# Slot table of token ids and gates formed on chip by one-hot products, in place of record scatters and loads

**Profile.** How to read it: one execution, slowest core, us unless ns; L and a number is a source line. 1 busy time by engine, 2 the same in 40 slices (tenths; PEclk the granted TensorE clock), 3 DMA queues, 4 the chain that set the end, 5 groups by cost and what they waited for, 6 DMA issues and landing times.

```text
span 820.7 us, 15180 instructions
## 1 busy us (share of the span) xinstructions
PE 786.9 (96%) x5091; PEld 698.3 (85%) x5091; DVE 462.8 (56%) x813; ACT 436.3 (53%) x853; POOL 439.6 (54%) x437
## 2 busy tenths in 40 slices
PE   7998899999999999999999999959999999999995
PEld 6887798997889999788999968848888888888884
DVE  3589665674646667443666635624545455545453
ACT  3576655564665556466555434523554545545543
POOL 3589986796758889674788427840122112221221
PEclk9999999999999999999999999979999999999998
DMA  9984432122312142221224021535455455564452
GB/s 340 321 277 132 158 130 73 52 91 97 114 35 67 62 155 91 73 62 35 65 65 154 26 77 65 138 62 157 146 159 186 153 174 165 165 195 146 157 187 85
DMA packets 49164, 104.47 MB, mean 127 GB/s; under 512 B 7681, under 2 KB 8963, under 8 KB 48614
## 3 DMA queue, kind: packets, MB, share of 16 engines
q1 hardware_dynamic: 43734, 92.18, 35.0%
q0 software_dynamic: 4944, 10.96, 4.6%
q10 hardware_dynamic: 432, 0.63, 0.2%
HBM read 94.29 MB, written 11.97 MB: 129 GB/s over the span
## 4 chain that ended last, share of the span: by engine, by line
PE 83%; POOL 6%; ACT 2%; DMA 2%; DVE 2%; issue 2%; another core or an unknown queue 1%; POOLq 0%; SPq 0%; ACTq 0%; DVEq 0%
PE banks L1682 9%; PE banks L1683 9%; PE banks L1684 9%; PE banks L1744 6%; PE banks L1746 5%; PE banks L1745 5%; PE banks L1912 5%; PE banks L1914 5%; PE banks L1913 5%; PE banks L1666 5%; PE banks L1668 5%; PE banks L1667 5%; POOL AL L587 2%; PE banks L1781 2%
## 5 line engine op out<-in xcount | busy, mean ns | idle before, releaser
L1682 PE MATMUL banks<-BH,AH 128*128 128x384 f32 x504 | 170.6, 338 | 3.9 <-ACT p_m L1333 2.7
L1684 PE MATMUL banks<-BH,AL 128*128 128x384 f32 x504 | 168.5, 334 | 0.0
L1683 PE MATMUL banks<-BL,AH 128*128 128x384 f32 x504 | 168.5, 334 | 0.0
L1682 PEld LDWEIGHTS banks<-BH,AH 128*128 128x128 f32 x504 | 94.6, 188 | 11.3 <-issue 5.0
L587 POOL TENSOR_TENSOR AL<-s_ab,AH 128x1024 fp32r<-128x1024 f32 x36 | 88.6, 2462 | 25.0 <-ACT AH L1287 25.0
L1683 PEld LDWEIGHTS banks<-BL,AH 128*128 128x128 f32 x504 | 94.7, 188 | 0.1
L1684 PEld LDWEIGHTS banks<-BH,AL 128*128 128x128 f32 x504 | 94.6, 188 | 0.0
L1744 PE MATMUL banks<-dH,hidH 128*128 128x512 f32 x216 | 85.6, 396 | 1.7 <-DVE hv L927 0.9
L738 POOL DMA_INDIRECT out<-yo,rec_cur x24 | 23.1, 964 | 116.1 <-ACT yo L1533 113.6
L1746 PE MATMUL banks<-dH,hidL 128*128 128x512 f32 x216 | 84.3, 390 | 0.0
L1745 PE MATMUL banks<-dL,hidH 128*128 128x512 f32 x216 | 84.3, 390 | 0.0
(11 more groups left out here) (200 smaller groups left out, 1673.7 us busy)
## 6 DMA issues: line engine op xcount, KB each, us to landing
wraw<-w_moe SPq DMA_DIRECT2D x168, 256.0 KB, 2.7
wraw<-w_moe SPq DMA_DIRECT2D x36, 512.0 KB, 3.6
vr<-v_rows SPq DMA_DIRECT2D x15, 320.0 KB, 4.9
qt<-q_t SPq DMA_DIRECT2D x16, 288.0 KB, 5.4
kt<-k_t SPq DMA_DIRECT2D x15, 288.0 KB, 4.1
kr<-k_rows SPq DMA_DIRECT2D x16, 256.0 KB, 3.5
hid<-w_out_t SPq DMA_DIRECT2D x3, 1024.0 KB, 9.2
y_rows<-y_sb SPq DMA_DIRECT2D x4, 768.0 KB, 6.7
```

The source lines that it names most:

```text
L1682: mm(to, wh, bh, start=first and k == 0, stop=False, skip_group_check=True)
L1683: mm(to, wh, bl, start=False, stop=False, skip_group_check=True)
L1684: i = mm(to, wl, bh, start=False, stop=k == 1, skip_group_check=True)
```

**Old kernel.**

- median of 3 runs: 823.65 us
- the profiled execution's own time: 822.32 us
- its span in the profile: 820.7 us
- mean granted clock of TensorE: 0.989
- PE busy: 786.9 us, 96%
- DVE, ACT, POOL busy: 462.8, 436.3, 439.6 us
- packets under 512 B: 7,681 of 49,164
- q0 software_dynamic (POOL's queue): 4,944 packets, 10.96 MB

**Task.**

```python
def _moe2_ref(x, w_gate, w_output_gate, w1, w2):      # x: 2304 x 512
    logits = x @ w_gate                                # 8 experts
    e_idx = np.argmax(logits, axis=1)
    ...
    gate_w = probs[np.arange(N), e_idx]
    eom = 1.0 / (1.0 + np.exp(-(x @ w_output_gate)))
    for e in range(E):
        mask = e_idx == e
        h = np.maximum(x[mask] @ w1[e], 0.0)
        ye = h @ w2[e]
        out[mask] = gate_w[mask, None] * eom[mask, e, None] * ye
```

**Modification.** Slots are now compact: each expert starts at the block where the one before ended, so the table has at most 14 blocks, 42 columns (`NCOL`) of 112 slots. It is kept in SBUF (`tab_id`, `tab_gate`). VectorE works out each expert's first slot, then a one-hot of each token's column, which is multiplied by the two parts of the id (VectorE) and by three bf16 parts of the gate (POOL), and a one-hot of its row. TensorE sums the products over tokens: the ids of the first 12 tiles in `match_ids`, the rest in `match_rest`. The 18 scatters and the loads of records are gone; POOL copies the next block's columns instead. `tokens_first` waits for the whole table. The core of the diff:

```diff
-REGION = -(-TOK // SLOTS) * SLOTS
 MAXB = (TOK + EXPERTS * (SLOTS - 1)) // SLOTS
 PLAN = 16
-TABLE = EXPERTS * REGION + SLOTS
-PER_REGION = REGION // SLOTS
+NCOL = MAXB * GROUPS
+PARTS_ID, PARTS_GATE = 2, 3
+NPART = PARTS_ID + PARTS_GATE
+CENTRE = (GROUP - 1) / 2
...
@@ sync @@
-            sp.dma_start(table, c_pad).then_inc(s_pad, 16)
...
@@ gpsimd @@
+                nc.gpsimd.memset(tab_id[:, NCOL:], TOK).then_inc(s_tab, 1)
+                nc.gpsimd.memset(tab_gate[:, NCOL:], 0.0).then_inc(s_tab, 1)
...
-                nc.gpsimd.tensor_tensor(rec[:, :, 1].bitcast(F32), col[:, 4, :], col[:, 3, :], ALU.mult).then_inc(s_gates, 1)
-                pool.wait_ge(s_rank, 1)
-                nc.gpsimd.tensor_scalar(slot_i[:], col[:, 5, :], 1.0, None, ALU.add).then_inc(s_gates, 1)
-                pool.wait_ge(s_gates, EXPERTS + 3)
-            def scatter_records(tiles):
-                for t in tiles:
-                    pool.indirect_dma_start(
-                        out=table, out_offset=bass.IndirectOffsetOnAxis(ap=slot_i[:, t:t + 1], axis=0),
-                        in_=rec[:, t, :], in_offset=None,
-                        bounds_check=TABLE - 1, oob_is_err=False).then_inc(s_scat, 16)
+                nc.gpsimd.tensor_tensor(col[:, 6, :], col[:, 4, :], col[:, 3, :], ALU.mult).then_inc(s_gates, 1)
+            def gate_columns():
+                pool.wait_ge(s_recip, 1)
+                for i in range(PARTS_GATE):
+                    part_i, rest_i = gate_partB[:, :, i], col[:, 6 if i % 2 == 0 else 7, :]
+                    nc.gpsimd.tensor_copy(part_i, rest_i).then_inc(s_gcol, 1)
+                    if i < PARTS_GATE - 1:
+                        pool.wait_ge(s_gcol, 2 * i + 1)
+                        nc.gpsimd.tensor_tensor(col[:, 7 if i % 2 == 0 else 6, :], rest_i, part_i, ALU.subtract).then_inc(s_gcol, 1)
+                        pool.wait_ge(s_gcol, 2 * i + 2)
+                pool.wait_ge(s_gcol, 2 * PARTS_GATE - 1)
+                pool.wait_ge(s_match, 1)
+                for i in range(PARTS_GATE):
+                    nc.gpsimd.tensor_tensor(id_colB[:, :, PARTS_ID + i, :], in_colB[:],
+                                            gate_partB[:, :, i:i + 1].to_broadcast([P, TILES, NCOL]), ALU.mult).then_inc(s_gcol, 1)
             def gather_first(gs):
...
-            AT_F = {5: range(0, 1), 6: range(1, 3), 7: range(3, 5), 9: range(5, 6)}
...
+                    if last and f == 7:
+                        gate_columns()
                     if last and f == F1 - 4:
                         gather_first((0, 1))
                     if last and f == F1 - 3:
                         gather_first((2,))
-                    if last and f in AT_F:
-                        scatter_records(AT_F[f])
-            scatter_records(range(6, TILES))
-            def load_record(row):
-                pool.dma_start(rec_next[:], table[bass.ds(row, SLOTS), :].rearrange(
-                    "(p g) c -> p g c", g=GROUPS)).then_inc(s_rec, 16)
+            def next_record(j):
+                columns = bass.ds(j * GROUPS + GROUPS, GROUPS)
+                nc.gpsimd.tensor_copy(rec_next[:, :, 0], tab_id[:, columns]).then_inc(s_rec, 1)
+                nc.gpsimd.tensor_copy(rec_next[:, :, 1].bitcast(F32), tab_gate[:, columns]).then_inc(s_rec, 1)
             def gather(j):
-                pool.wait_ge(s_rec, j * 16 + 16)
+                pool.wait_ge(s_rec, j * 2 + 2)
                 if isinstance(j, int):
                     pool.wait_ge(s_xtr, j * KD + KD)
                 else:
             pool.wait_ge(s_plan, 1)
             nb = pool.value_load(nblocks[0:1, 0:1], min_val=1, max_val=MAXB)
-            row = pool.value_load(plan[0:1, 1, 1:2], min_val=0, max_val=EXPERTS * REGION)
-            pool.wait_ge(s_scat, 16 * TILES)
-            load_record(row)
-            pool.dma_start(rec_cur[:], table[0:SLOTS, :].rearrange("(p g) c -> p g c", g=GROUPS)).then_inc(s_rec0, 16)
+            pool.wait_ge(s_tab, 4)
+            next_record(0)
             pool.wait_ge(s_ylate, 16 * FRESH)
             gather(0)
             with pool.Fori(1, nb) as j:
-                row = pool.value_load(plan[0:1, 1, bass.ds(j + 1, 1)], min_val=0, max_val=EXPERTS * REGION)
                 scatter(j)
                 hold(pool, s_cur, j + 1)
-                load_record(row)
+                next_record(j)
                 gather(j)
             scatter(nb)
...
@@ vector @@
+                dve.wait_ge(s_lconst, 16 * 6)
+                counts = incl[:, :, TILES - 1].rearrange("p (o e) -> p o e", o=1).to_broadcast([P, EXPERTS, EXPERTS])
+                link(V.tensor_tensor(per_block[:], counts, counts_c[:, 0], ALU.is_gt))
+                link(V.tensor_reduce(firsts[:, 0, :], per_block[:].rearrange("p m e -> p e m"), AX.X, ALU.add))
+                link(V.tensor_tensor(per_block[:], firsts[:, 0:1, :].to_broadcast([P, EXPERTS, EXPERTS]), counts_c[:, 1], ALU.mult))
+                link(V.tensor_reduce(firsts[:, 1, :], per_block[:], AX.X, ALU.add))
                 link(V.tensor_tensor(work[:], incl[:], banks[:, COUNT, STARTS].rearrange("p (e t) -> p e t", e=EXPERTS), ALU.add))
+            def slots():
+                link(V.tensor_tensor(work[:], work[:], firsts[:, 1, :].rearrange("p (e o) -> p e o", o=1).to_broadcast(NTE), ALU.add))
                 link(V.tensor_tensor(work[:], work[:], onehotB[:], ALU.mult))
                 V.tensor_reduce(col[:, 5, :], work[:].rearrange(T_E), AX.X, ALU.add).then_inc(s_rank, 1)
             def slot_rows():
                 dve.wait_ge(s_rank, 1)
-                link(V.tensor_scalar(rowR[:], col[:, 5, :], 1.0 / GROUPS, ROUND, ALU.mult, ALU.add))
+                link(V.tensor_scalar(rowR[:], col[:, 5, :], 1.0 / GROUP, ROUND, ALU.mult, ALU.add))
+                link(V.tensor_scalar(quotB[:, :, 0], rowR[:], ROUND, float(NCOL), ALU.subtract, ALU.min))
+                link(V.scalar_tensor_tensor(out=restB[:, :, 0], in0=quotB[:, :, 0], scalar=-float(GROUP), in1=col[:, 5, :],
+                                            op0=ALU.mult, op1=ALU.add))
+            wide = [P, TILES, NCOL]
+            def slot_columns():
                 dve.wait_ge(s_small, 4)
-                link(V.tensor_scalar(quotB[:, :, 0], rowR[:], ROUND, 2.0 * GROUP, ALU.subtract, ALU.min))
-            def slot_columns():
-                wide = [P, TILES, GCOLS]
-                link(V.scalar_tensor_tensor(out=rest[:, :, 0], in0=quotB[:, :, 0], scalar=-float(GROUPS), in1=col[:, 5, :],
-                                            op0=ALU.mult, op1=ALU.add))
-                link(V.tensor_tensor(in_col[:], col_no[:].to_broadcast(wide), rest[:].to_broadcast(wide), ALU.is_equal))
-                for part_no in range(2):
-                    V.tensor_tensor(id_colB[:, :, part_no, :], in_col[:], id_parts[:, :, part_no:part_no + 1].to_broadcast(wide),
-                                    ALU.mult).then_inc(s_match, 1)
+                V.tensor_tensor(in_colB[:], col_no[:].to_broadcast(wide), quotB[:].to_broadcast(wide), ALU.is_equal).then_inc(s_match, 1)
+            def id_column(part_no):
+                dve.wait_ge(s_match, 1)
+                V.tensor_tensor(id_colB[:, :, part_no, :], in_colB[:], id_parts[:, :, part_no:part_no + 1].to_broadcast(wide),
+                                ALU.mult).then_inc(s_match, 1)
             def slot_match(third):
                 t = slice(third * THIRD, (third + 1) * THIRD)
                 V.tensor_tensor(in_rowB[:, t, :], row_noB[:].to_broadcast([P, THIRD, GROUP]),
-                                quotB[:, t, :].to_broadcast([P, THIRD, GROUP]), ALU.is_equal).then_inc(s_match, 1)
+                                restB[:, t, :].to_broadcast([P, THIRD, GROUP]), ALU.is_equal).then_inc(s_match, 1)
             def find_ids():
                 dve.wait_ge(s_idsum, 1)
                 ids = banks[0:GROUP, COUNT, IDS]
...
+            def gate_inverse():
+                dve.wait_ge(s_gates, EXPERTS + 2)
+                V.reciprocal(col[:, 6, :], col[:, 6, :]).then_inc(s_recip, 1)
+            def take_table():
+                dve.wait_ge(s_idsum, 2)
+                ids = banks[0:GROUP, COUNT, IDS]
+                link(V.tensor_copy(id_low[:], ids[:, NCOL:2 * NCOL]))
+                V.scalar_tensor_tensor(out=tab_id[:, 0:NCOL], in0=ids[:, 0:NCOL], scalar=float(P),
+                                       in1=id_low[:], op0=ALU.mult, op1=ALU.add).then_inc(s_tab, 1)
+                V.tensor_reduce(tab_gate[:, 0:NCOL], ids[:, PARTS_ID * NCOL:].rearrange("p (i c) -> p c i", i=PARTS_GATE),
+                                AX.X, ALU.add).then_inc(s_tab, 1)
             def pick_slots(g):
                 t = slice(TILES - FRESH, TILES)
-                dve.wait_ge(s_match, 5)
+                dve.wait_ge(s_match, 6)
                 V.tensor_tensor(pick[:, :, g * GROUP:(g + 1) * GROUP], in_rowB[:, t, :],
```

(165 more changed lines are left out.)

10 lines of the change are left out of this document (removed).

**Effect.** Change in run time: -1.4%.

The kernel after takes 812.52 us (median of 4 runs, 811.56 to 812.80) against 824.10 us before (4 runs, 823.45 to 825.19): a ratio of 0.9856, 95% interval 0.9839 to 0.9873. Its profiled execution has a span of 810.6 us, against 820.7.

A forecast was written before the change was run, and what follows sets the result against it. TensorE was taken to bound the kernel almost everywhere (96% busy). The sum 823.65 - 11.8 + 2.5 = 814.3 us was put at 813.5, range 809 to 826.5.

The forecast's parts named there:

- Reading the stall as the scatters' doing: Before TensorE's product at 542.92: its 9.77 us idle and ACT's 11.54 us were laid to POOL's record scatters; inferred, not shown.
- the guess at what is held up: In ACT's 11.54 us idle time: the scatters' traffic holds up something ACT needs, most likely its instructions.
- The part of the y stores: At ACT's stall: the y stores, with the scatters' traffic, hold up what ACT needs; no size of their own.
- The gain in TensorE's stretch: Around TensorE's product at 542.92: 9.8 us of idle time go, and about 2 us of slow clock.
- The price of the added work: TensorE's added products about 1.2 us, late low half dL about 1.3 us; 2.5 us added in the sum.
- The products: On TensorE: 30 small wider products in place of 12, which took 0.8 us; about 1.2 us more.
- the late low half dL: Tenth and eleventh chunks: POOL, held about 7 us by new work, may deliver dL late; about 1.3 us.
- The last step: From the sum of 814.3 us down to 813.5, since POOL may meet its deadline.
- POOL's wide products: On POOL: three products of 756 columns, some 2 us each, by proportion from 0.767 us for 256 columns.
- The loads of records in the loop: In the expert loop: removing them wins nothing, since TensorE waits nowhere there.
- The strongest way to slower: ACT's stall has another cause (y stores or its own code) and stays, added work in full: 826 us; slower 0.19.

**Why the prediction was right.**

**The main cause.** The kernel became 11.6 us faster (824.10 to 812.52 us) because the record scatters are gone: twelve of them, issued by POOL one behind the other 1.28 us apart, held up the hand-over of finished work between engines. Before the change ACT stood idle for 11.54 us with all its inputs ready by the program, TensorE idled 9.77 us for it, and ran on at a granted clock of 0.66 in the ten microseconds behind. Two runs show it from both sides: the kernel before without its last twelve scatters takes 809.1 us (822.9 with them, in the same session), and the kernel after with twelve scatters put back, into a table that nobody reads, takes 824.15 us, and all that had been gained is lost.

**Reading the stall as the scatters' doing** was right, and the guess at what is held up was not. The prediction supposed that ACT's instructions came late. The semaphore updates in the trace of the kernel before tell otherwise: TensorE's three counts that ACT waits for belong to products that end at 530.67, 531.91 and 533.15 us, and their updates are recorded at 541.43, 541.52 and 541.62, ACT going on 20 ns behind the first. In the kernel after such an update comes 10 to 20 ns behind its product. It was the signal that came late, not the code. With the scatters moved, the same happened to other signals: 9.61 us with the scatters held back until the late stores of y had landed, 9.32 us with twelve inside the loop.

**The part of the y stores**, which the prediction counted in, is none: without those stores the kernel before still takes 823.2 us, and with the scatters after them 823.0 (822.9 unchanged, in the same session).

**The gain in TensorE's stretch** was put at 9.8 us of idle time and 2 us of slow clock (6.77 us of work at 0.66 of the clock), 11.8 together. From the first transposes to the last product the traces show 284.21 us before and 272.37 after: 11.8.

**The price of the added work** was too small: 2.5 us against 3.7 (35.53 to 39.21 us between the count products and the first transposes; 35.44 with POOL's gate columns and the second set of table products taken out, a run of 808.25 us). The products were sized about right, 1.4 us for the 18 new ones where 1.2 was the estimate. The term that failed was the late low half dL, the low part of the weights that POOL makes for TensorE: 1.3 us against 2.3 in three waits (a wait of 0.7 us for the low half hidL went away in the same stretch). The last step, from the sum's 814.3 down to 813.5 because POOL might meet its deadline, went the wrong way too. POOL's wide products were even cheaper than thought (1.56 us each, not 2), but the low halves beside them went from 0.767 to 0.915 us on average, and each comes twice for a chunk.

**Left out of the sum**: the end. POOL's last instruction, a drain, took 8.19 us behind 78 DMAs of POOL and 5.96 behind 51. With 66 DMAs it took 7.20 us, and with 63 on the new kernel 6.79: 0.06 to 0.08 us for each DMA that POOL issued. The count is not all of it, for with POOL's gate columns left out, and the same 51 DMAs, it took 5.65. The end gave 2.2 us more and hid the price that was put too low; the forecast of 813.5 is close in part by this cancelling, which is luck.

**The loads of records in the loop** win nothing, as was said: a pass takes 32.70 us before and 32.69 after. They ran on POOL in time that nobody waited for.

**The strongest way to slower** was that the stall had another cause and stayed. Both such causes fell: with ACT's code unchanged and twelve scatters fewer the wait was gone (809.1 us), and without the stores it stayed (11.7 us, 823.2).

**Why six cost little and twelve much.** With six scatters in a row (813.51 us) TensorE's count for ACT was held for 1.9 us, with twelve for up to 11. The updates tell why: signals of the first 3 us of the row pass, one due about 7 us into it is held, and the last of the held ones comes at the latest 2.2 us after its end, so at 1.28 us apart the hold lasts about as long as the row still goes on; that is read from these traces and was not tested with other lengths. With 2.4 to 3 us between the scatters twelve cost 4.6 us in the median; the one trace of it shows no such held count but late loads of weights, ACT waiting up to 6.95 us for one.

The Trainium skill, page "DMA: Bandwidth & Descriptors", section "Anatomy of one DMA — SWDGE (gpsimd) path", says of one DMA's fixed cost that many descriptors can be emitted before the incremental cost shows. No run here varies the descriptors of one DMA; POOL's own time for issuing one stays at 0.97 to 1.5 us in all the rows, and the cost measured here stands elsewhere, in the signals of others. The section "Why a DMA increments its semaphore by 16 and not by 1" says that all 16 DMA engines post their count to the semaphore for a DMA of POOL, whatever its shape. The trace agrees (16 updates for the one load of records into rec_next, at 546.44 to 546.84 us; 192 packets of 4 bytes more in POOL's queue with twelve scatters than without). Whether these signals, the packets that carry the records, or POOL's way of writing the descriptors is what blocks the others stays open. No run here separates the three. The traces also lose records while signals are held (14 of 96 counts for the late y stores are recorded before the change, 96 after); whether the recording itself takes part in the blocking, no run here tells either.

**To carry to other kernels.**

When an engine idles with no releaser on the core and its inputs are ready by the program, look at what POOL issues at that time: a row of small indirect DMAs can hold up the signals between the other engines, even if nobody waits for their data and even if none of their records is written. To find out, put such DMAs, aimed at a buffer of their own, into a version that hasn't got them: that prices them apart from the work that replaces them. And before giving POOL new work in a stage, see what else it feeds there; here 2.3 of the 3.7 us that the change cost were waits for a low half that POOL was late with, and two gate parts instead of three, with the table formed one chunk later, cut the stretch by 2.6 us, though no gain was shown in the whole time.

**What the runs showed of the hardware.**

- A row of small indirect DMAs from POOL, 1.28 us apart, delays semaphore updates between other engines by up to 11 us (an update at 541.43 us for a product that ended at 530.67). Signals of the first 3 us of a row were in time; the last of the held ones came 0.9 to 2.2 us after the row's end. Twelve in a row cost 11.6 us, six 1.0, which is within the noise.
- It isn't the records: with every index out of bounds 12 scatters cost 10.0 us, and as gathers of 8 bytes 8.3 us. In the first case the queue still had as many packets (4,464).
- At 2.4 to 3 us apart 12 scatters cost 4.6 us; in the trace a load of weights kept ACT waiting for 6.95 us, and the counts near 540 us were in time.
- POOL's drain at the end of the program grows by 0.06 to 0.08 us with each DMA that POOL has issued (78, 66, 63, 57 and 51 DMAs: 8.19, 7.20, 6.79, 6.29 and 5.96 us). With the same 51 DMAs and less other work on POOL it took 5.65 us.
